# A linear-attention and two-MLP kernel: per-head q products on the two row halves of the array, the kv work spread between tiles, and the weight splits moved from GpSimd to ScalarE and VectorE

### What does this kernel compute?

```python
kv = np.einsum('bhsd,bhse->bhde', k, v)
out = np.einsum('bhsd,bhde->bhse', q, kv)
rms = np.sqrt(np.mean(out * out, axis=-1, keepdims=True) + 1e-06)
x = (out / rms * g_norm)      # heads side by side: [2304, 512]
h = x @ w_in                  # [2304, 2048]
g = h * np.tanh(softplus(h))
x = g @ w_out                 # then the second MLP in the same way
```

### What was edited?

The diff does these things:

- `attend` makes each head by itself: eight matmuls a segment in place of four, each with 64 rows (partitions 0 to 63 for the first head of a pair, 64 to 127 for the second) and 64 moving columns. The first heads go to one PSUM bank, the second heads to the next, each half used; there are three such pairs of banks in place of four banks. `kvb` is 64 columns wide and needs no zeros. The heads' order inside a tile is now (half, pair), and `w_in`'s rows are reordered on the host to match.
- `kv_ps` and `x_ps` have one bank each in place of two. k and v come in one array `kv_pairs`, in four DMAs a batch with rows of 5 KB and 4 KB; the 64 rest rows of two pairs share the 128 partitions.
- `pair_kv` of a batch no longer stands at the batch's start: `KV_AT` puts the pairs one by one behind the tiles before it. `turn_x(t-3)` runs at every tile from 3 on.
- ACT and DVE run `first_root` and `scale_out` at every tile one behind. `kv_blocks` is one copy on ACT. `msa` is gone: its scale and its epsilon are folded into `rc`, `rf` and the gain `gn4`, a tiny product of POOL.
- The first block's high parts (`xs_hi`) are made by ACT, the low parts by DVE, one chunk a tile at tiles 8 to 11.
- The sixteen units of `w_in` and `w_out` are cut by ACT (high) and DVE (low), three of them at tiles 6, 13 and 15 and thirteen in the first steps of the first MLP. POOL keeps the units of the second MLP. `ORDER` alternates from the start.

The diff, cut to its core:

```diff
-def opened(t):
-    return max(n for n in STARTS if n <= t)
-
-
-ORDER = ([("in", n) for n in range(U1 // 2 + 1)]
-         + [x for n in range(U1 // 2 - 1) for x in (("out", n), ("in", U1 // 2 + 1 + n))]
-         + [("out", n) for n in range(U1 // 2 - 1, U1)]
+KV_AT = {1: [(1, 0)], 2: [(1, 1)], 3: [(1, 2), (1, 3)]}
+for _b in range(2, B):
+    for _c in range(KC):
+        KV_AT.setdefault(STARTS[_b] - KC + _c, []).append((_b, _c))
+XP_AT = 2 * STARTS[1]
+SPLIT_AT = {XP_AT - 2: 0, XP_AT + KC + 1: 1, XP_AT + KC + 3: 2}
+
+
+ORDER = ([("in", 0)] + [x for n in range(U1 - 1) for x in (("in", n + 1), ("out", n))] + [("out", U1 - 1)]
...
-        kv_ps = [bank[:, n, 0:KC * D].rearrange("p (c e) -> p c e", c=KC) for n in range(2)]
-        x_ps = [bank[:, 2 + n, :] for n in range(2)]
-        o_ps = [bank[:, 4 + n, :] for n in range(4)]
+        kv_ps = bank[:, 0, 0:KC * D].rearrange("p (c e) -> p c e", c=KC)
+        x_ps = bank[:, 3, :]
+        o_ps = [bank[:, n:n + 2, 0:KC * D] for n in (1, 4, 6)]
...
-                    sp.wait_ge(kv_mm, b - 1)
-                if b == 0:
-                    for c in range(KC):
-                        sp.dma_start(kvt[n][:, c, 0:SC, :], kv_main[b, :, c]).then_inc(kv_in0[c], 16)
-                        sp.dma_start(kvt[n][0:SR, c, SC, :], kv_rest[b, :, c]).then_inc(kv_in0[c], 16)
-                else:
-                    sp.dma_start(kvt[n][:, :, 0:SC, :], kv_main[b]).then_inc(kv_in[b], 16)
-                    sp.dma_start(kvt[n][0:SR, :, SC, :], kv_rest[b]).then_inc(kv_in[b], 16)
+                    sp.wait_ge(kv_mm, KC * (b - 1))
+                for h in range(KH):
+                    for e, part in enumerate((slice(0, SC + 1), slice(SC + 1, KS))):
+                        sp.dma_start(kvt[n][:, h, part, :], kv_pairs[b, :, h, part, :]).then_inc(kv_in[b][2 * h + e], 16)
...
+            pool.wait_ge(gains, 32)
+            nc.gpsimd.tensor_scalar(gn4[:, :], gn[:, :], -4.0, 0.0, ALU.mult, ALU.add).then_inc(gain_set, 1)
+            unit = [2 * U1]
+            pool.wait_ge(stage_used, 2 * U1)
...
+                n, h = b % 2, c // 2
+                pe.wait_ge(kv_in[b][c], 16)
+                if b >= 1 and c == 0:
+                    pe.wait_ge(kv_sb, b)
                 for a in range(SC + 1):
-                    rows = P if a < SC else SR
+                    if a < SC:
+                        rows, at = slice(0, P), a + c % 2 * (SC + 1)
+                    else:
+                        rows, at = slice(c % 2 * SR, c % 2 * SR + SR), SC
+                        if b * KC + c > 0:
+                            pe.wait_ge(kv_mm, b * KC + c)
                     for e in range(0, P, D):
-                        last = nc.tensor.matmul(kv_ps[n][e:e + D, c, :], kvt[n][0:rows, c, a, e:e + D],
-                                                kvt[n][0:rows, c, a, P + e:P + e + D], start=(a == 0), stop=(a == SC))
-                if c == KC - 1:
-                    last.then_inc(kv_mm, 1)
+                        last = nc.tensor.matmul(kv_ps[e:e + D, c, :], kvt[n][rows, h, at, e:e + D],
+                                                kvt[n][rows, h, at, P + e:P + e + D], start=(a == 0), stop=(a == SC))
+                last.then_inc(kv_mm, 1)
...
-                if t >= 4:
-                    pe.wait_ge(att_y, t - 3)
+                if t >= 3:
+                    pe.wait_ge(att_y, t - 2)
                 for b, s, n, r in segments(t):
                     if s <= P:
-                        pe.wait_ge(kv_sb, 2 * (b + 1))
+                        pe.wait_ge(kv_sb, b + 1)
                         pe.wait_ge(q_in[b], 16)
                     for c in range(KC):
-                        last = nc.tensor.matmul(o_ps[t % 4][r:r + n, c * P:(c + 1) * P], qs[b % 2][:, c, s:s + n],
-                                                kvb[b % 2][:, c, :], start=True, stop=True)
+                        for e in range(2):
+                            d = slice(e * D, (e + 1) * D)
+                            last = nc.tensor.matmul(o_ps[t % 3][r:r + n, e, c * D:(c + 1) * D],
+                                                    qs[b % 2][d, c, s:s + n], kvb[b % 2][d, c, :], start=True, stop=True)
...
+                if t >= 1:
+                    pe.wait_ge(att_x, t)
                 for c in range(KC):
-                    last = nc.tensor.transpose(x_ps[t % 2][:, c * P:(c + 1) * P], xk[t % 3][:, c * P:(c + 1) * P],
+                    last = nc.tensor.transpose(x_ps[:, c * P:(c + 1) * P], xk[t % 3][:, c * P:(c + 1) * P],
...
-                        pe.wait_ge(kv_sb, 2 * B)
-                    elif 2 <= s < 4:
+                        pe.wait_ge(kv_sb, B)
+                    elif s == 1:
+                        pe.wait_ge(att_y, NT - 2)
+                    elif s == 3:
...
-                if t in STARTS[1:]:
-                    for c in range(KC):
-                        pair_kv(STARTS.index(t), c)
-                        if c < XL:
-                            turn_x(t - XL + c)
                 attend(t)
-                if t - XL >= opened(t):
-                    if t == XL:
-                        pe.wait_ge(ident_dma, 16)
+                for b, c in KV_AT.get(t, ()):
+                    pair_kv(b, c)
+                if t == XL:
+                    pe.wait_ge(ident_dma, 16)
+                if t >= XL:
...
+            def kv_blocks(b):
+                act.wait_ge(kv_mm, KC * (b + 1))
+                if b >= 2:
+                    act.wait_ge(att_mm, ENDS[b - 2])
+                nc.scalar.activation(kvb[b % 2][:, :, :], kv_ps, ACT.Copy).then_inc(kv_sb, 1)
+
+            def split_unit(u):
+                kind, n = ORDER[u]
+                if kind == "out" and n == 0:
+                    act.wait_ge(kv_mm, KC * B)
+                elif kind == "out" and n == 1:
+                    act.wait_ge(att_t, NT)
+                act.wait_ge(stage_in[u % 2], 16 * (u // 2 + 1))
+                hi = win_hi if kind == "in" else wout_hi
+                nc.scalar.activation(hi[:, n * UNIT:(n + 1) * UNIT], stage[u % 2][:, :], ACT.Copy).then_inc(whi, 1)
+
+            def first_x_part(c):
+                if c == 0:
+                    act.wait_ge(att_x, KC)
+                nc.scalar.activation(xs_hi[:, c, :], X[:, c, 0:TB], ACT.Copy).then_inc(xs_hi_done, 1)
+
+            kv_blocks(0)
             for t in range(NT):
                 square(t)
-                if t - 1 >= opened(t):
+                if t >= 1:
                     first_root(t - 1)
-                if t - XL >= opened(t):
+                if t + 1 in STARTS:
+                    kv_blocks(STARTS.index(t + 1))
+                if t >= XL:
                     keep_x(t - XL)
-                if t + 1 in STARTS:
-                    first_root(t)
-                    for n in range(XL):
-                        keep_x(t + 1 - XL + n)
+                if XP_AT <= t < XP_AT + KC:
+                    first_x_part(t - XP_AT)
+                if t in SPLIT_AT:
+                    split_unit(SPLIT_AT[t])
...
+            split_unit(len(SPLIT_AT))
             for s in range(1, NS - 1):
                 if s % NJ == 1 and s > NJ:
                     keep_acc(s // NJ - 1)
                 gate(s)
                 g_part(s)
+                if len(SPLIT_AT) + s < 2 * U1:
+                    split_unit(len(SPLIT_AT) + s)
...
+                dve.wait_ge(xs_hi_done, c + 1)
+                vec.tensor_tensor(xs_lo[:, c, :], X[:, c, 0:TB], xs_hi[:, c, :], ALU.subtract).then_inc(xs_lo_done, 1)
+
+            def split_unit(u):
+                kind, n = ORDER[u]
+                dve.wait_ge(whi, u + 1)
+                hi, lo = (win_hi, win_lo) if kind == "in" else (wout_hi, wout_lo)
+                cols = slice(n * UNIT, (n + 1) * UNIT)
+                vec.tensor_tensor(lo[:, cols], stage[u % 2][:, :], hi[:, cols], ALU.subtract).then_inc(stage_used, 1)
...
+                vec.tensor_reduce(ms[t % 3][:, :], sq[t % 2].rearrange("p (h e) -> p h e", h=H), AX_X, ALU.add).then_inc(att_ms, 1)
...
+                vec.scalar_tensor_tensor(out=rc[:, :], in0=ms[t % 3][:, :], scalar=D * RMS_EPS, in1=rsq[:, :],
+                                         op0=ALU.add, op1=ALU.mult).then_inc(att_c, 1)
...
-            kv_blocks(0)
+            dve.wait_ge(consts_set, 2)
             for t in range(NT):
                 mean_square(t)
-                if t - 1 >= opened(t):
+                if t >= 1:
                     scale_out(t - 1)
-                if t + 1 in STARTS:
-                    scale_out(t)
-                    if t + 1 == STARTS[2]:
-                        x_parts(0, (0, 1))
-                    if t + 1 == STARTS[3]:
-                        x_parts(0, (2, 3))
-                    kv_blocks(STARTS.index(t + 1))
+                if XP_AT <= t < XP_AT + KC:
+                    first_x_part(t - XP_AT)
+                if t in SPLIT_AT:
+                    split_unit(SPLIT_AT[t])
```

(59 more changed lines are left out.)

44 lines of the change are left out of this document (18 added, 26 removed).

### What does the profiler show before the change?

One profiled execution on the slowest core, in us unless ns is written; L12 is line 12 of the kernel. 1 busy time (PEld: TensorE's weight loads), 2 busy tenths in 40 slices (PEclk: granted clock), 3 DMA queues, 4 the chain that ended last, 5 costly groups with the idle time before them and its releaser, 6 DMA issues.

```text
span 706.5 us, 8596 instructions
## 1 busy us (share of the span) xinstructions
PE 667.8 (95%) x3480; PEld 561.0 (79%) x3480; DVE 258.2 (37%) x498; ACT 219.4 (31%) x408; POOL 92.7 (13%) x64
## 2 busy tenths in 40 slices
PE   4876689999999999999999999999899999999998
PEld 4665568888888889988888888888688888888886
DVE  0668952113211122141111412115855555555542
ACT  1423342222222223222222322223444444444432
POOL 0134992000000000000000002607400000000000
PEclk9978799999999999999999999999999999999999
DMA  8982342000000000000000000301000000000001
GB/s 302 325 300 90 119 147 63 0 1 0 1 1 0 1 0 2 1 1 0 1 0 1 1 0 1 120 0 52 10 31 16 30 16 31 15 31 16 30 16 45
DMA packets 10391, 32.07 MB, mean 45 GB/s; under 512 B 1264, under 2 KB 2416, under 8 KB 9840
## 3 DMA queue, kind: packets, MB, share of 16 engines
q1 hardware_dynamic: 10352, 31.53, 13.2%
HBM read 26.81 MB, written 4.72 MB: 45 GB/s over the span
## 4 chain that ended last, share of the span: by engine, by line
PE 88%; DVE 6%; issue 3%; DMA 2%; SPq 1%; ACT 0%; DVEq 0%
PE bank L297 23%; PE bank L299 23%; PE bank L298 23%; PE bank L428 4%; PE bank L426 4%; PE bank L427 4%; PE bank L441 2%; DMA kvt<-kv_rest 2%; PE bank L314 1%; DVE rc L680 1%; DVE ms L664 1%; PE bank L338 1%; PE bank L328 1%; DVE rsq L675 0%; SPq L216 0%
## 5 line engine op out<-in xcount | busy, mean ns | idle before, releaser
L699 DVE TENSOR_TENSOR g_lo<-gb,g_hi 128x512 fp32r<-128x512 f32 (+1 forms) x80 | 59.6, 745 | 290.8 <-ACT g_hi L520 290.8
L513 ACT ACTIVATE gb<-bank 128x512 f32<-128x512 f32 (+1 forms) x80 | 44.4, 555 | 285.3 <-PE bank L299 285.3
L297 PE MATMUL bank<-xs_hi,win_hi 128*128 128x512 f32 (+1 forms) x320 | 119.0, 372 | 0.2
L298 PE MATMUL bank<-xs_lo,win_hi 128*128 128x512 f32 (+1 forms) x320 | 118.2, 369 | 0.0
L299 PE MATMUL bank<-xs_hi,win_lo 128*128 128x512 f32 (+1 forms) x320 | 118.2, 369 | 0.0
L297 PE MATMUL bank<-g_hi,wout_hi 128*128 128x512 f32 (+1 forms) x320 | 117.8, 368 | 0.1
L298 PE MATMUL bank<-g_lo,wout_hi 128*128 128x512 f32 (+1 forms) x320 | 117.7, 368 | 0.0
L299 PE MATMUL bank<-g_hi,wout_lo 128*128 128x512 f32 (+1 forms) x320 | 117.7, 368 | 0.0
L297 PEld LDWEIGHTS bank<-xs_hi,win_hi 128*128 128x128 f32 x320 | 60.6, 190 | 11.5 <-DVE xs_lo L643 1.5
L299 PEld LDWEIGHTS bank<-xs_hi,win_lo 128*128 128x128 f32 x320 | 60.6, 189 | 10.2
L297 PEld LDWEIGHTS bank<-g_hi,wout_hi 128*128 128x128 f32 x320 | 60.3, 188 | 10.5 <-issue 0.5
(11 more groups left out here) (69 smaller groups left out, 768.3 us busy)
## 6 DMA issues: line engine op xcount, KB each, us to landing
kvt<-kv_main SPq DMA_DIRECT2D x3, 2048.0 KB, 11.4
stage<-w_in SPq DMA_DIRECT2D x12, 512.0 KB, 3.7
stage<-w_out SPq DMA_DIRECT2D x12, 512.0 KB, 3.4
qs<-qt SPq DMA_DIRECT2D x4, 1152.0 KB, 10.6
out<-ot SPq DMA_DIRECT2D x18, 256.0 KB, 2.0
kvt<-kv_main SPq DMA_DIRECT2D x4, 512.0 KB, 5.1
kvt<-kv_rest SPq DMA_DIRECT2D x3, 256.0 KB, 14.2
kvt<-kv_rest SPq DMA_DIRECT2D x4, 64.0 KB, 6.5
```

The source lines that it names most:

```text
L297: nc.tensor.matmul(dst, w_hi, x_hi, start=start, stop=False)
L298: nc.tensor.matmul(dst, w_hi, x_lo, start=False, stop=False)
L513: nc.scalar.activation(gb[s % 2][:, 0:n], h_ps[s % 4][:, 0:n], ACT.Mish).then_inc(g_done, 1)
L699: vec.tensor_tensor(g_lo[s % 2][:, 0:n], gb[s % 2][:, 0:n], g_hi[s % 2][:, 0:n], ALU.subtract).then_inc(glo_done, 1)
```

### How long did it take before?

| What | us |
|---|---|
| Median of 3 runs (lowest, highest) | 708.89 (708.74, 709.36) |
| Profiled execution | 708.36 |
| Its span | 706.5 |
| PE busy in the span | 667.8 (95%) |
| DVE, ACT, POOL busy | 258.2, 219.4, 92.7 |
| Mean granted TensorE clock | 0.978 of 2.4 GHz |

### What happened to the run time?

The edit saved 2.6% of the run time.

| | before | changed |
|---|---|---|
| Median of the runs, us | 708.89 | 690.73 |
| Ratio (95% interval) | | 0.9738 (0.9723 to 0.9753) |
| Profiled execution, us (span) | 708.36 (706.5) | 706.40 (704.6) |
| Last `turn_x` starts at, us | 93.94 | 82.82 |
| From there to the end of the span | 612.6 | 621.8 |

The change gains 18.2 us; 28.9 were forecast. The profiled execution of the changed kernel is not one of its usual ones: it took 706.4 us and the other four 690.6 to 691.0. Its rows serve for the prices of instructions and for the time behind the stage. Medians further down are those of the usual executions.

What follows compares the result with a forecast made beforehand. The attention stage, with DVE held up by POOL's subtractions, was taken as what the change could shorten. The last turn_x at 65.0 instead of 93.94 us gains 28.9: 708.4 - 28.9 = 679.5, plus 0.5, 680 us; range 670 to 695.

Steps and rivals of the forecast that it cites:

- What bounds the stage: Attention stage, the first 94 us: POOL's weight subtractions stretch DVE's operations; without them these fall back to undisturbed length.
- The mark and the sum: End of the attention stage: the last turn_x starts at 65.0 us in place of 93.94, a gain of 28.9 us.
- hand-overs: From pair to copy to attend at three batch starts: copies of about 0.4 us and their waits, 2 us estimated.
- What follows it is the same work before and after: Behind the last turn_x: the same work in both kernels, 614 us to the end.
- The price of `attend`: On PE: sixteen half-row instructions a tile at 70 ns each, 1.1 us a tile, about what it was.
- Rival 1: On PE: halves don't overlap, weight loads set the pace, attend 2.0 us a tile; total 694 us; chance 0.20.
- The start is at the half clock ... 2.7 us more: PE at the stage's start: half clock as before, for some 5.5 us, costing 2.7 us more.
- Rival 2: Attention stage: the clock drops and returns more than once, about 4 us a drop; two make 688 us; chance 0.15.
- dense work brought the clock back each time: PE in the stage: argument against the case of a half clock throughout, total 741 us, chance 0.03.
- DVE, ACT and DMA steps: Subtractions 1.38 us each on DVE, ACT's additions hidden, first attend at 13.0 us, thirteen MLP splits at no cost.

Runs made afterwards that it cites:

- a4_full_pad: The changed kernel with attend on all 128 rows and 64 unused bytes a partition behind gn4, putting the addresses back: 676.5 us, ratio 0.9544.
- a2_full: The changed kernel with attend undone: four matmuls a segment on all 128 rows, block-diagonal kvb, one bank a tile: 684.3 us, ratio 0.9654.
- a3_pad: The changed kernel with 64 unused bytes a partition behind gn4, putting the addresses back: 681.0 us, ratio 0.9614.
- a5_rows: The changed kernel with attend's sixteen products each on all 128 rows, zeros in the other half of kvb: 703.9 us, ratio 0.9931.
- a8_order: a3_pad with the four first heads of a segment ahead of the four second ones, so neighbours use the same rows: 715.1 us, ratio 1.0105.
- a6_warm: a3_pad with twelve unneeded 128x128 matmuls of zeros on PE before the first kv pair: 683.2 us, ratio 0.964.
- a7_full_warm: a4_full_pad with twelve unneeded 128x128 matmuls of zeros on PE before the first kv pair: 677.8 us, ratio 0.9569.

### Why was the prediction right or wrong?

The sum of the parts, by medians: the kernel before 708.1 to 708.9; the splits alone 691.8 (17 us); the new order, loads and banks with full rows and old addresses 676.5 (another 15.3, by difference: these were not taken apart); the halves 681.0 (4.5 given back); the addresses 690.7 to 691.0 (10 given back).

- **What bounds the stage** was read rightly. POOL's subtractions held DVE up; with them gone, operations on 8 columns are back at 167 ns, and 17 us come from that part alone.
- **The mark and the sum.** 65.0 us were forecast for the last turn. With full rows and the clock up it is 61.35 us in `a4_full_pad` and 61.55 in `a2_full`; in the changed kernel 82.82 us profiled, near 67 us in the usual executions. For these the stage is 2 us off the forecast, and that is in part luck, since two errors cancel. The sum was too long for the clock that it assumed: `attend(13)`, forecast at 49.6 us, starts at 44.6 in `a4_full_pad`, where the estimated 2 us of hand-overs are a single wait of 0.34 us, a tile's four products cost 0.89 and not 1.1 us, and the first `attend` comes 0.7 us sooner. The low clock then took more than that back.
- **"What follows it is the same work before and after"** is the step that failed. The work is the same, but the matmuls of a long step cost 3.8 ns more each, and most tiles of the second MLP 0.19 us more. 9.2 of the 10.7 us by which 680 was missed are here (621.8 in place of 612.6 us). About 1 us of them is no matter of addresses: `down(0)` now waits 0.96 us for `g_lo` behind the last turn, as it does in `a3_pad` and `a4_full_pad` (0.94) and did not before. The text named the 614 us behind the turn as a thing that could refute it; the diff's two lines on small tiles were not read as a change to every operand behind them.
- **The price of `attend`**: 1.1 us forecast, 1.04 measured at the full clock (65 ns an instruction; the row below has 1.11 with the end of the last one, and the next turn starts at 67.49), 1.90 at the low one. The size was right for a wrong reason. The prediction took the streams as the bound and no overlap of the halves. On full rows halving the stream saves next to nothing (`a5_rows`, 108 against 111 ns), which points to the loads, and alternating the halves helps (`a8_order`, at the low clock). That these two together make the 65 ns is argued, not shown.

```profile
66.45 1.11 PE L321 MATMUL bank<-kvb,qs 64*128 64x64 f32 x16
```

- **Rival 1**, with 125 ns an instruction, is out: 65 were measured. The Trainium skill's rule that a weight load costs by its columns and not by its rows (TensorE: Matmul & The Clock Gate, LDWEIGHTS) stood beside it. The traces agree in part: on full rows a product with half the stream stays near its old price (108 ns), but at the low clock neighbours on the same 64 rows cost 176 ns and full rows 225, with 128 columns loaded in both. The Trainium skill also says that a load overlaps with matmuls in flight only where the row group differs (the same page, Part 3: Packing small matmuls — row/col tiling). `a8_order` agrees, 2.81 against 1.90 us.
- **The clock.** "The start is at the half clock ... 2.7 us more", and then full, was wrong for the changed kernel. Rival 2 had drops behind PE waits. Its drop in the last five tiles did come in both profiled executions (waits of 0.41 and 1.16 us for DVE, then the low clock from about 72 to 80 us). But the long low stretch ahead of it has no PE waits from 16 us on, and the clock stays low all the same. The reasoning that "dense work brought the clock back each time" was drawn from full-row work. The usual executions lose 4.5 us (`a3_pad` against `a4_full_pad`) to 6.7 us (the changed kernel against `a2_full`) to the halves, clock and price together, and the profiled ones 15.7 us more.
- **DVE, ACT and DMA steps** held: 1.22 us a 1024-column subtraction (1.38 forecast), the first `attend` at 12.2 us (13.0), no wait of PE in the thirteen steps with splits but the one of `down(0)`.

The range held the result because it reached up for rivals that are not what happened; that is luck too. What stays open: why the first execution of each half-row kernel with alternating halves is 15 to 21 us longer (four of four), what in the half-row stream keeps the clock from coming up, and what in an operand's place makes a matmul 1 to 7 ns longer.

### What carries over to other kernels?

When a change adds or removes a small tile, list the addresses of the big operands before and after and pad back: here 64 bytes were worth half of the measured gain. Packing a product onto halves of the rows is not free even where its tile price is not far off (1.04 against 0.89 us here), since the clock of everything else in the stretch is at stake; compare a full-row version by the pitch of work that did not change (here the kv pairs, 0.88 or 1.46 us). And don't take a busy PE for a fast one: here it was busy throughout at half its clock.

### What the hardware did that was not expected

- A matmul of 512 columns takes 0.227 us or 0.228 to 0.233 by 64 bytes in the place of its operands: 681.0 against 691.0, 676.5 against 684.3, 708.1 against 718.6 us.
- PE busy without a gap for 45 us and more on half-row products, kv pairs and transposes stays at 1.2 GHz in the profiled executions (the changed kernel to 64.4 us, `a3_pad` and `a6_warm` to about 81, `a8_order` to 96.6). The same instructions with all rows in the products bring it up at about 33 us (`a5_rows`), half as many with twice the moving columns at about 18 (`a2_full`).
- A clock raised ahead of the first `attend` falls around its start, behind 1.9 us of waiting for q, on half and on full rows alike (`a6_warm`, `a7_full_warm`).
- The granted clock of a stretch reads 1.00 ahead of the first change of clock, whatever the durations say.
- Same-half neighbours cost 176 ns, alternating halves 119, full rows 225 (`a8_order`, the changed kernel, `a5_rows`; all at the low clock, 128 columns loaded, 64 streamed).
